# Attention, routing and two MLPs on one core: first values behind the queries, weight pieces two steps later, and one-hot columns laid out by pair and compared on three engines

### What is the reference?

```python
def attention(q, k, v):                      # batch 4, heads 8, sequence 576, head 64
    scores = (q @ k.T) / sqrt(64)            # key within the 64 positions that end at the query
    attn = softmax(where(mask, scores, -1e9))
    return attn @ v

def moe(x, w_gate, w_noise, noise, w1, w2):  # x: 2304 x 512, 8 experts, hidden 1024
    noisy = x @ w_gate + log1p(exp(x @ w_noise)) * noise
    top2 = the two largest of noisy per token; weights = softmax over the two
    for e in range(8):
        out[mask] += weight * (relu(x[mask] @ w1[e]) @ w2[e])

def moe2(x, w_in, w_out):                    # 512 -> 2048 -> 512
    h = x @ w_in
    g = h if h >= 1, 0 if h <= -1, else (h + 1)**2 / 4
    return g @ w_out
```

### What was edited?

- The four loads of block 0's values go from ScalarE's DMA queue, behind the keys, to SyncE's, behind the queries. The load of block 3's keys is issued in step 1 and no longer at the start.
- `cast_piece` and `low_piece` come two steps later each.
- `oh_hi` and `id_cols` are laid out with the pair (36) outside and the slot tile (43) inside, so that what `find_tokens` reads for one pair is contiguous. The multiples of 128 come from an iota in bf16 and no longer from a ScalarE copy.
- Of the 36 columns of `oh_lo`, VectorE compared 24 and GpSimd 12. Now VectorE compares 19 and GpSimd 9, and ScalarE makes 8, each by a square of the difference and a relu of one minus it.
- `find_tokens` goes through the columns in another order, the five `keep_busy` matmuls between its parts are gone, and the 16 behind it are 14.

```diff
--- before.py
+++ after.py
@@ -30,7 +30,7 @@
 GRID = 1.5 * 2.0 ** 30
 
 
-FIRST_CONSTANTS, ODD_CONSTANTS, EVEN_CONSTANTS, ALL_CONSTANTS = 7, 12, 17, 28
+FIRST_CONSTANTS, ODD_CONSTANTS, EVEN_CONSTANTS, ALL_CONSTANTS = 7, 12, 17, 29
 ROUTE_NEGABS, ROUTE_PICKED, ROUTE_GAP, ROUTE_LOW, ROUTE_HIGH = 2, 17, 18, 28, 30
 
 
@@ -68,7 +68,7 @@
     GT = 256
     TPG = GT // P
     BIG, BT, BIGS = 512, 4, (N - GT) // 512
-    ON_DVE, ON_POOL = (8, 16, 20, 24), (30, 34, 36)
+    ON_DVE, ON_ACT, ON_POOL = (6, 12, 16, 19), (23, 27), (32, 35, 36)
     GB, LAG, DIRECT = 8, 2, 4
     FC = FF2 // P
     FP = FC // 2
@@ -109,11 +109,11 @@
         tri = sb("tri", [P, E, E])
         io_lo = sb("io_lo", [P, P], BF16)
         io_hi = sb("io_hi", [P, TILES])
+        io_grid = sb("io_grid", [P, TILES], BF16)
         nz = sb("nz", [P, NT, E])
         io_t = sb("io_t", [P, 2, NT], BF16)
         io_p = sb("io_p", [P, 1])
         zeros = sb("zeros", [P, D])
-        sb("align", [P, 24])
 
 
         with ExitStack() as s1:
@@ -165,9 +165,9 @@
             e_of = sb("e_of", [1, 2, TILES])
             e_int = sb("e_int", [1, TILES], I32)
             oh_lo = sb("oh_lo", [P, 2 * NT, P], BF16)
-            oh_hi = sb("oh_hi", [P, TILES, 2 * NT], BF16)
-            id_cols = sb("id_cols", [P, 2, TILES, 2 * NT], BF16)
-            all_hi = sb("all_hi", [P, TILES, 2 * NT], BF16)
+            oh_hi = sb("oh_hi", [P, 2 * NT, TILES], BF16)
+            id_cols = sb("id_cols", [P, 2 * NT, 2, TILES], BF16)
+            col_sq = sb("col_sq", [P, 2, P])
 
         with ExitStack() as s3:
             sb = sb_in(s3)
@@ -260,7 +260,8 @@
         logits_done = sem("logits_done")
         x_stored = [sem(f"x_stored{c}") for c in range(CH)]
         route, route_act = sem("route"), sem("route_act")
-        onehots, pool_onehots = sem("onehots"), sem("pool_onehots")
+        onehots, act_onehots, pool_onehots = sem("onehots"), sem("act_onehots"), sem("pool_onehots")
+        col_squared = sem("col_squared")
         rank_done, ids_done = sem("rank_done"), sem("ids_done")
         tokens_ready, tables_ready = sem("tokens_ready"), sem("tables_ready")
         piece_cast, high_ready = sem("piece_cast"), sem("high_ready")
@@ -312,8 +313,9 @@
                 if b == 1 and i + 2 < BLOCKS:
                     sp.wait_ge(q_spread, 2 * B * (i + 1))
                     load_q(i + 2)
-                    if i >= 1 and i + 3 < BLOCKS:
+                    if i >= 1:
                         sp.wait_ge(scored, B * (i + 1))
+                    if i + 3 < BLOCKS:
                         load_k(i + 3)
                 if i >= 1 and i + 1 < BLOCKS:
                     sp.wait_ge(pv_done, s + 1)
@@ -325,6 +327,8 @@
 
             for at in (slice(0, 1), slice(1, 2), slice(2, 4)):
                 sp.dma_start(q_ring[:, 0, at], qT[0, :, at]).then_inc(q0_loaded[at.start], 16)
+            for b in range(B):
+                sp.dma_start(v_ring[0:Q, b], vW[b, 0:Q]).then_inc(v0_loaded[b], 16)
             sp.wait_ge(k0_loaded[2], 16)
             load_k(1)
             load_q(1)
@@ -333,7 +337,6 @@
             for b in range(B):
                 load_v(b, 1)
             load_k(2)
-            load_k(3)
             sp.dma_start(nz[:].rearrange("p t e -> p (t e)"), noise).then_inc(nz_loaded, 16)
             for s in range(G):
                 step(s)
@@ -507,6 +510,8 @@
                                 allow_small_or_imprecise_dtypes=True))
             step(nc.gpsimd.iota(io_hi[:], pattern=[[1, TILES]], base=0, channel_multiplier=0,
                                 allow_small_or_imprecise_dtypes=True))
+            step(nc.gpsimd.iota(io_grid[:], pattern=[[P, TILES]], base=0, channel_multiplier=0,
+                                allow_small_or_imprecise_dtypes=True))
             step(nc.gpsimd.iota(io_t[:], pattern=[[0, 2], [1, NT]], base=0, channel_multiplier=0,
                                 allow_small_or_imprecise_dtypes=True))
             step(nc.gpsimd.iota(io_p[:], pattern=[[0, 1]], base=0, channel_multiplier=1,
@@ -527,7 +532,7 @@
 
 
             pool.wait_ge(route, ROUTE_LOW)
-            for c in range(ON_DVE[-1], 2 * NT):
+            for c in range(ON_ACT[-1], 2 * NT):
                 inst = nc.gpsimd.tensor_scalar(oh_lo[:, c], io_lo[:], lo_f[:].rearrange("p a t -> p (a t)")[:, c:c + 1],
                                                None, ALU.is_equal)
                 if c + 1 in ON_POOL:
@@ -632,22 +637,17 @@
                         act.wait_ge(logits_done, t)
                     nc.scalar.activation(xT_blk[:].rearrange("p a h u q -> p (a h u q)"), XT_ps[:],
                                          ACT.Copy).then_inc(xT_copied, 1)
-                if s >= 6 and s % 2 == 0 and s < 6 + 8 * PIECES:
-                    cast_piece((s - 6) // 2)
+                if s >= 8 and s % 2 == 0 and s < 8 + 8 * PIECES:
+                    cast_piece((s - 8) // 2)
 
             nc.scalar.preload_act_table_set("natural_log_exp_and_others")
 
             def first_k(at):
                 act.dma_start(k_ring[:, 0, at], kT[0, :, at]).then_inc(k0_loaded[at.start], 16)
-
-            def first_v(b):
-                act.dma_start(v_ring[0:Q, b], vW[b, 0:Q]).then_inc(v0_loaded[b], 16)
 
             first_k(slice(0, 1))
             first_k(slice(1, 2))
             first_k(slice(2, 4))
-            for b in range(B):
-                first_v(b)
             for s in range(G + 4):
                 step(s)
 
@@ -656,15 +656,19 @@
             nc.scalar.activation(sp_t[:], t_a[:], ACT.Exp).then_inc(route_act, 1)
             act.wait_ge(route_act, 1)
             nc.scalar.activation(rest[:], sp_t[:], ACT.Ln, bias=1.0).then_inc(route_act, 1)
-            act.wait_ge(const_ready, ALL_CONSTANTS)
-            nc.scalar.activation(all_hi[:], io_hi[:].unsqueeze(2).to_broadcast([P, TILES, 2 * NT]),
-                                 ACT.Copy, scale=float(P)).then_inc(route_act, 1)
             act.wait_ge(route, ROUTE_GAP)
             nc.scalar.activation(ex[:, 1], ex[:, 0], ACT.Exp).then_inc(route_act, 1)
 
 
             act.wait_ge(route, ROUTE_HIGH)
-            nc.scalar.activation(id_cols[:, 1], oh_hi[:], ACT.Copy, scale=io_p[:, 0:1]).then_inc(route_act, 1)
+            nc.scalar.activation(id_cols[:, :, 1], oh_hi[:], ACT.Copy, scale=io_p[:, 0:1]).then_inc(route_act, 1)
+            for k, c in enumerate(range(ON_DVE[-1], ON_ACT[-1])):
+                if k >= 2:
+                    act.wait_ge(act_onehots, k - 1)
+                nc.scalar.activation(col_sq[:, k % 2], io_lo[:], ACT.Square, scale=-1.0,
+                                     bias=lo_f[:].rearrange("p a t -> p (a t)")[:, c:c + 1]).then_inc(col_squared, 1)
+                act.wait_ge(col_squared, k + 1)
+                nc.scalar.activation(oh_lo[:, c], col_sq[:, k % 2], ACT.Relu, scale=-1.0, bias=1.0).then_inc(act_onehots, 1)
 
             act.wait_ge(ids_done, 1)
             act.wait_ge(tables_ready, 1)
@@ -824,8 +828,8 @@
                         x_blk[:, t % CH, u].rearrange("p (j d) -> p j d", j=J),
                         X_ps[k % 2][:, 0:JQ].rearrange("p (j d) -> p j d", j=J),
                         rowinv[:, k % 2].unsqueeze(2).to_broadcast([P, J, Q]), ALU.mult).then_inc(x_ready, 1)
-                if s >= 7 and s % 2 and s < 7 + 8 * PIECES - 4:
-                    low_piece((s - 7) // 2)
+                if s >= 9 and s % 2 and s < 9 + 8 * PIECES - 4:
+                    low_piece((s - 9) // 2)
 
             for s in range(G + 3):
                 step(s)
@@ -894,13 +898,13 @@
             then(nc.vector.tensor_scalar(rest_f[:], on_grid[:], GRID, None, ALU.subtract))
 
 
-            dve.wait_ge(route_act, 3)
             pairs = "p a t -> p (a t)"
-            hi_row, t_row = (a[:].rearrange(pairs).unsqueeze(1) for a in (rest_f, io_t))
+            all_cols = [P, 2 * NT, TILES]
+            hi_row, t_row = (a[:].rearrange(pairs).unsqueeze(2).to_broadcast(all_cols) for a in (rest_f, io_t))
             lo_col = lo_f[:].rearrange(pairs)
-            then(nc.vector.tensor_tensor(oh_hi[:], all_hi[:], hi_row.to_broadcast([P, TILES, 2 * NT]), ALU.is_equal))
+            then(nc.vector.tensor_tensor(oh_hi[:], io_grid[:].unsqueeze(1).to_broadcast(all_cols), hi_row, ALU.is_equal))
             assert n[0] == ROUTE_HIGH
-            then(nc.vector.tensor_tensor(id_cols[:, 0], oh_hi[:], t_row.to_broadcast([P, TILES, 2 * NT]), ALU.mult))
+            then(nc.vector.tensor_tensor(id_cols[:, :, 0], oh_hi[:], t_row, ALU.mult))
             for c in range(ON_DVE[-1]):
                 inst = nc.vector.tensor_scalar(oh_lo[:, c], io_lo[:], lo_col[:, c:c + 1], None, ALU.is_equal)
                 if c + 1 in ON_DVE:
@@ -921,7 +925,7 @@
             then(nc.vector.tensor_scalar(tile_loads[:], e_of[:, 1], 4.0, None, ALU.mult))
             then(nc.vector.tensor_scalar(last_tile[:], end_tile[0:1], 1.0, None, ALU.add))
 
-            dve.wait_ge(route_act, 4)
+            dve.wait_ge(route_act, 3)
```

(21 more changed lines are left out.)

### Where does the old version spend its time?

How to read it: one execution, slowest core, us unless ns; L and a number is a source line. 1 busy time by engine, 2 the same in 40 slices (tenths; PEclk the granted TensorE clock), 3 DMA queues, 4 the chain that set the end, 5 groups by cost and what they waited for, 6 DMA issues and landing times.

```text
span 1090.9 us, 17718 instructions
## 1 busy us (share of the span) xinstructions
PE 1072.8 (98%) x5896; PEld 890.2 (82%) x5897; DVE 344.4 (32%) x669; ACT 347.4 (32%) x795; POOL 395.6 (36%) x314
## 2 busy tenths in 40 slices
PE   8999799999999999999999999999999999999998
PEld 6899468888888888888888888988888888888886
DVE  5888721122111221122111221332332233333222
ACT  4666212112222222222222221523334335334333
POOL 6332278549743618082644604940010101100000
PEclk9999989999999999999999999999999999999999
DMA  7775445997442413233332401240011102101001
GB/s 223 235 250 159 136 137 187 337 304 236 160 150 73 168 48 121 110 116 135 100 131 77 165 28 59 88 135 20 20 35 44 39 1 78 39 1 39 1 1 39
DMA packets 50480, 120.58 MB, mean 111 GB/s; under 512 B 7104, under 2 KB 12352, under 8 KB 49920
## 3 DMA queue, kind: packets, MB, share of 16 engines
q0 software_dynamic: 16688, 62.66, 17.5%
q1 hardware_dynamic: 19744, 32.36, 9.4%
q10 hardware_dynamic: 14000, 24.91, 6.9%
HBM read 87.14 MB, written 32.77 MB: 110 GB/s over the span
## 4 chain that ended last, share of the span: by engine, by line
PE 93%; DVE 2%; DMA 1%; ACT 1%; issue 1%; POOL 0%; ACTq 0%; SPq 0%; DVEq 0%; POOLq 0%
PE bank L1203 7%; PE bank L1205 7%; PE bank L1220 7%; PE bank L1222 7%; PE bank L1204 7%; PE bank L1221 7%; PE bank L1268 6%; PE bank L1270 6%; PE bank L1269 6%; PE bank L1261 6%; PE bank L1263 6%; PE bank L1262 6%; PE bank L1228 3%; PE bank L1065 2%; PE bank L1187 2%; PE bank L1091 2%
## 5 line engine op out<-in xcount | busy, mean ns | idle before, releaser
L423 POOL TENSOR_TENSOR Wl<-stage,Wh 128x2048 fp32r<-128x2048 f32 x36 | 165.7, 4604 | 3.0
L942 DVE COPY y_out<-bank 128x512 f32<-128x512 f32 x43 | 29.7, 691 | 363.7 <-PE bank L1222 355.4
L1203 PE MATMUL bank<-Wh,xT_h 128*128 x344 | 138.5, 403 | 1.2 <-issue 1.2
L1205 PE MATMUL bank<-Wh,xT_l 128*128 x344 | 134.5, 391 | 0.0
L1220 PE MATMUL bank<-Wh,hT_h 128*128 x344 | 134.1, 390 | 0.4 <-issue 0.3
L1222 PE MATMUL bank<-Wh,hT_l 128*128 x344 | 134.2, 390 | 0.0
L1204 PE MATMUL bank<-Wl,xT_h 128*128 x344 | 133.8, 389 | 0.0
L1221 PE MATMUL bank<-Wl,hT_h 128*128 x344 | 133.8, 389 | 0.0
L980 DVE SCALAR_TENSOR_TENSOR bank<-bank,square 128x512 f32<-128x512 f32 x72 | 50.4, 699 | 254.9 <-ACT square L722 254.9
L693 ACT ACTIVATE hT_h<-bank 128x512 fp32r<-128x512 f32 x86 | 46.9, 596 | 258.4 <-PE bank L1228 258.2
L421 POOL CAST Wh<-stage 128x2048 fp32r<-128x2048 f32 x36 | 68.5, 1902 | 154.5 <-PE bank L1222 150.6
(11 more groups left out here) (163 smaller groups left out, 1728.9 us busy)
## 6 DMA issues: line engine op xcount, KB each, us to landing
stage<-w POOLq DMA_DIRECT2D x32, 1024.0 KB
y_sorted<-y_out ACTq DMA_DIRECT2D x43, 256.0 KB
x_in<-x_sorted ACTq DMA_DIRECT2D x39, 256.0 KB
x_sorted<-gath_b SPq DMA_DIRECT2D x20, 256.0 KB
x_sorted<-gath_a SPq DMA_DIRECT2D x19, 256.0 KB
x_rows<-x_blk SPq DMA_DIRECT2D x36, 128.0 KB, 2.9
k_ring<-kT SPq DMA_DIRECT2D x8, 512.0 KB, 5.3
q_ring<-qT SPq DMA_DIRECT2D x8, 512.0 KB, 4.8
```

The costliest lines, as they stand in the source:

```text
L423: nc.gpsimd.tensor_tensor(Wl[:, s, cols], stage[:, c % 2], Wh[:, s, cols], ALU.subtract).then_inc(w_ready, 1)
L1203: nc.tensor.matmul(H_ps[a][:], xT_h[:, u, k], high, start=(k == 0), stop=False)
L1205: mm = nc.tensor.matmul(H_ps[a][:], xT_l[:, u, k], high, start=False, stop=(k == KD - 1))
```

### What were the times without the change?

| | before |
|---|---|
| median of 3 runs | 1091.85 us (1089.96 to 1093.13) |
| time of the profiled execution | 1092.51 us |
| its span | 1090.9 us |
| TensorE busy | 1072.8 us (98%) |
| VectorE busy | 344.4 us (32%) |
| ScalarE busy | 347.4 us (32%) |
| GpSimd busy | 395.6 us (36%) |
| granted TensorE clock, mean over the span | 0.995 |
| share of TensorE in the chain that ended last | 93% |

### Faster or slower?

Run time stayed within half a per cent, down by 0.48%.

The changed kernel took 1087.10 us (median of 20 runs, 1085.33 to 1091.49) against 1092.64 us for the kernel before on the same chip (median of 20, 1089.02 to 1094.83). The ratio is 0.9952, 95% interval 0.9944 to 0.9960, so the gain is 5.2 us (4.4 to 6.1) by the ratio; the two medians lie 5.5 us apart.

A forecast was written before the change was run, and what follows sets the result against it. The prediction took two stretches, early attention and the routing's token search, to decide, with TensorE almost gapless behind both. 2.3 + 2.6 = 4.9 us, less 0.2, gave 1091.85 - 4.7 = 1087.1 us, range 1084.6 to 1089.8.

The forecast's parts named there:

- The whole 2.3 us of the gap comes back: Attention: TensorE's 2.30 us gap behind ScalarE's 4.09 us wait for the first expert weight piece's DMA should vanish entirely.
- The search ends 2.6 us earlier: Routing: with contiguous columns and no five fillers, the token search should end near 140.4 us, before about 143.0 us.
- the last supplier: Token search: ScalarE should end near 139.6 to 140.4 us, after GpSimd (137.8) and VectorE (137 to 138).
- ScalarE's pairs of square and relu: Token search: eight dependent pairs of about 0.7 us each, behind a 1.6 us product that ends near 134 us.
- The two wide VectorE products: Token search: may slow by up to 0.7 us each where one operand now repeats inside, moving ScalarE to about 140.4.
- GpSimd's columns: Token search: 9 columns at 0.74 us each, ending near 137.8 us.
- 0.2 us for the fillers behind the search: Behind the token search: 0.2 us subtracted from the gain for what the 14 fillers at half clock hold back.
- The loads count for nothing: Attention: block 0's values start at about the same time on either DMA queue, so nothing was counted for them.
- The way to a slower kernel: Values delay block 1's keys and queries some 3 us, search gains nothing, later weight stalls add 3 us: 1095 us; slower 0.03.

### Why was the prediction right, and where its terms were off?

The forecast was 1087.1 us, a gain of 4.7 us, made of 2.3 us in attention, 2.6 us in the token search, and 0.2 us given back. Measured were 1087.10 us and a gain of 5.2 us (4.4 to 6.1). That forecast and median agree to a tenth is luck in part: the forecast was taken from 1091.85 us, the median of three runs, and the kernel before took 1092.64 us in the median of twenty.

The main cause of the outcome, by the timed runs, is that ScalarE no longer takes up the first piece of the expert weight before its DMA has landed. With the pieces put two steps later and nothing else changed, the kernel gained 3.2 us (ratio 0.9971, 0.9961 to 0.9981), and attention was 2.2 us shorter in its trace. The second cause is the shorter token search, 12.27 us before and 9.68 us after from the low part of the slots to the copy of the tokens. By the traces alone the search is the larger part, and which of the two gives more of the 5.2 us is not settled. How the 2.6 us divide between the contiguous columns, the missing fillers and the share that ScalarE took over was not measured part by part; without the five fillers alone, the columns still strided, the search took 10.54 us.

Point by point:

- **"The whole 2.3 us of the gap comes back."** The gap closed, as forecast. With the pieces alone attention was 2.2 us shorter; in the trace of the full change only 1.6 us, since GpSimd came to the queries of step 8 at 25.93 us, 0.7 us later than before: it issued the weight's load 0.45 us later and had one iota more (0.24 us). TensorE waited 0.58 us for them, so in this execution GpSimd's small constants were on the critical path. In a second trace of the same attention code, where TensorE came there 0.6 us later, it did not wait, and attention was 2.2 us shorter.
- **What the forecast left out: the clock behind the gap.** The prediction priced the gap by its length. In the trace of the kernel with only the search changed, where the gap is kept, TensorE ran at half clock (1.2 GHz) for some 7 us right behind it and attention took 3.1 us longer than in the trace of the kernel before. With 22 matmuls that compute nothing in the gap the clock stayed at full, the mean clock was 0.9965 and not 0.9948 (0.0017 of 1091 us is 1.9 us), and the kernel gained 3.3 us against before and not 0.9. This does not happen in each execution: of four traces with the gap open two show it, and that of the kernel before does not, which is why its rows gave no hint. The Trainium skill, "TensorE: Matmul & The Clock Gate", section "HAM oscillation — how this bites in real kernels", says that waits for a DMA which recur in a loop send the engine back to the slow clock; the traces here show it at one single wait, in some executions. In the full change the clock is a small term: with the pieces moved alone its mean was 0.9964 against 0.9961 for the kernel before timed beside it, 0.3 us of 1091.
- **"The search ends 2.6 us earlier."** It ended 2.6 us earlier against the low part of the slots, and ScalarE was the last supplier, as forecast. The close match holds for this pair of traces: in two others with the search of before it took 11.65 us and not 12.27, which makes the gain 2.0 us. ScalarE's pairs of square and relu took 0.63 us each, not 0.7. The two wide VectorE products took 1.84 and 1.82 us (1.03 and 1.02 before), 0.8 us more each where at most 0.7 was allowed for. GpSimd's columns took 0.92 us each in the mean and not 0.74, and still ended ahead of ScalarE. The quicker pairs made up for the slower product ahead of them. This alone showed in the time only once the clock held: the changed search by itself gained 0.9 us (ratio 0.9981 to 1.0002), with the gap filled 3.3 us, and in the trace of that kernel the search and the stretch behind it were 3.1 us shorter than before.
- **"0.2 us for the fillers behind the search."** In the trace of the full change it was more: the 14 fillers took 5.78 us, nearly all at half clock and not 0.33 us each, and held the first transposes until 4.3 us behind the gather's issue. The stretch to the first expert matmul was 7.66 us against 7.13 before, a loss of 0.5 us; with 8 fillers it was 6.72 us. But in two other traces with 14 fillers more of them ran at full clock, and it took 6.75 and 6.83 us, a gain of 0.3 to 0.4 us. So the term has no fixed sign: it hangs on the clock of the single execution.
- **"The loads count for nothing."** With the value loads and block 3's keys moved alone the ratio was 1.0006 (0.9994 to 1.0018).
- **The way to a slower kernel** (values that delay the next keys, slow ScalarE pairs, stalls of the later pieces) did not come: none of the three is in the traces.

Timed part by part, attention gave 3.2 us where the forecast had 2.3, which the interval (2.1 to 4.3) still holds, and the routing gave 0.9 us where it had 2.4, which lies outside (-0.2 to 2.1). The two separate gains sum to 4.1 of 5.2 us. The difference is within the noise. It also has the size of what the clock took from the search alone (mean clock 0.9948 against 0.9961 for the kernel before timed beside it, 1.4 us), though what lowered the clock there below that of the kernel before is open. In the trace of the changed kernel with 8 fillers the parts are 2.2, 2.6 and 0.4 us, which sum to the measured 5.2.

### What carries over to other kernels?

Price an idle gap of TensorE by its length plus what the clock may lose behind it, and look at the mean clock of many executions, as one trace may happen to hold it. Compare it with the mean of the kernel before, timed side by side, and mind that it also counts stretches in which half clock costs little. When a consumer on an in-order queue meets a DMA that has not landed, move its place in the queue before changing the transfer. Fillers took 0.41 us each at half clock and 0.23 us at full (5.78 and 3.18 us for 14): count them by the slow rate against the wait that they are to cover, and give a TensorE operand that is read column by column a contiguous layout.

### What did the runs show of the hardware?

- The clock can fall behind one gap of 2.2 to 2.4 us in a stretch that is otherwise dense. It fell behind gaps of 2.41 us (changed search only) and 2.18 us (without the five fillers), with granted clocks of 0.50 to 0.79 in the 4 us from 32 us on. It held at 1.00 behind gaps of 2.30 us (the kernel before) and 2.90 us (the loads moved alone). TensorE's attention code is the same in the first three, so the gap's length alone does not decide it.
- A VectorE product of two bf16 operands of 1548 numbers took 1.03 us with both read contiguously inside and 1.84 us with one repeated inside. The Trainium skill, "VectorE: DVE Perf Modes", section "What auto-detection actually checks", ties the double rate to 16-bit tensors with a step of one; the trace agrees.
- GpSimd's comparison of 128 numbers took 0.74 us in the mean before and 0.92 us after. The median was 0.71 and 0.70 us, the longest 1.06 and 1.87 us: only the first three after, which ran beside VectorE's two wide products, were slow (4.29 us together), and the last six took 0.67 us each. That the products are the cause was not tested.
- TensorE's multiplication of 86 bf16 numbers read with a stride of 72 bytes took 0.17 us at half clock (14 in 2.43 us in the kernel before, granted clock 0.50) and at full clock (22 in 3.70 us in the kernel without the five fillers, granted clock 1.00). Read contiguously, at full clock, it took 0.07 us (25 in 1.86 us).
- The first 20 us of identical code, up to the first transposed rows, took between 19.59 and 21.61 us.
